# A banded attention stage turned by whole tiles: third turned bank, six probability buffers, first tile loaded in halves

**Profiler page.** The page is one execution under the profiler, slowest core; times in us unless marked ns, Lnnn a source line. Parts: engine busy times, 40 slices in busy tenths (PEclk is TensorE's granted clock), DMA queues, the critical chain, the costliest instruction groups (busy, mean ns, idle before and its releaser), DMA issues.

```text
span 505.3 us, 11541 instructions
## 1 busy us (share of the span) xinstructions
PE 494.9 (98%) x4047; PEld 436.7 (86%) x4047; DVE 352.2 (70%) x1045; ACT 214.8 (43%) x578; POOL 221.9 (44%) x292
## 2 busy tenths in 40 slices
PE   8899999999999999999999999999999999999995
PEld 6677777988998999989999899998899988999993
DVE  4999999636633788645888448884478864588843
ACT  4999999646524222333222342223422223322222
POOL 3989999843321233324333343333423332433333
PEclk9999999999999999999999999999999999999998
DMA  8477776930001200021000210002010002100021
GB/s 298 112 227 215 246 255 176 333 128 0 3 0 46 80 1 1 3 60 62 0 0 0 62 62 0 0 0 62 3 59 0 0 14 49 64 1 2 0 65 66
DMA packets 19150, 34.80 MB, mean 69 GB/s; under 512 B 2705, under 2 KB 3473, under 8 KB 19105
## 3 DMA queue, kind: packets, MB, share of 16 engines
q1 hardware_dynamic: 18160, 33.35, 20.7%
q10 hardware_dynamic: 432, 0.79, 0.4%
q0 software_dynamic: 512, 0.08, 0.1%
HBM read 25.47 MB, written 8.74 MB: 68 GB/s over the span
## 4 chain that ended last, share of the span: by engine, by line
PE 96%; DMA 1%; DVE 1%; issue 0%; POOL 0%; ACT 0%; DVEq 0%; ACTq 0%
PE bank L1112 14%; PE bank L1114 13%; PE bank L1113 13%; PE bank L1221 13%; PE bank L1222 13%; PE bank L1220 13%; PE both L1172 6%; PE bank L1148 6%; PE bank L1137 5%; DMA q_sb<-in_q 1%; POOL probs L447 0%; DVE both L992 0%; PE bank L1120 0%; PE both L1251 0%; DVE probs L778 0%
## 5 line engine op out<-in xcount | busy, mean ns | idle before, releaser
L503 POOL TENSOR_TENSOR g_hl<-g_tmp,g_hl 128x384 fp32r<-128x384 f32 x96 | 119.3, 1243 | 259.9 <-ACT g_hl L648 245.7
L642 ACT ACTIVATE g_tmp<-g_tmp 128x384 f32<-128x384 f32 x96 | 50.4, 524 | 210.0 <-DVE g_tmp L930 210.0
L1112 PE MATMUL bank<-xt_h,win_h 128*128 128x384 f32 x384 | 130.1, 339 | 0.4 <-issue 0.4
L1114 PE MATMUL bank<-xt_h,win_l 128*128 128x384 f32 x384 | 129.6, 337 | 0.0
L1113 PE MATMUL bank<-xt_l,win_h 128*128 128x384 f32 x384 | 129.0, 336 | 0.0
L1222 PE MATMUL bank<-wout_h,g_hl 128*128 128x512 f32 x288 | 113.7, 395 | 0.0
L1221 PE MATMUL bank<-wout_l,g_hl 128*128 128x512 f32 x288 | 113.6, 394 | 0.0
L1220 PE MATMUL bank<-wout_h,g_hl 128*128 128x512 f32 x288 | 112.7, 391 | 0.0
L930 DVE TENSOR_SCALAR g_tmp<-bank 128x384 f32<-128x384 f32 x96 | 53.0, 552 | 72.4 <-PE bank L1114 71.5
L841 DVE CUSTOM_DVE_ANT_0 both<-x_rows_sb,gates 128x512 f32<-128x512 f32 x90 | 96.6, 1115 | 0.0
L935 DVE TENSOR_TENSOR g_tmp<-bank,g_tmp 128x384 f32<-128x384 f32 x96 | 53.5, 558 | 50.6 <-ACT g_tmp L642 50.6
(11 more groups left out here) (85 smaller groups left out, 453.6 us busy)
## 6 DMA issues: line engine op xcount, KB each, us to landing
q_sb<-in_q SPq DMA_DIRECT2D x18, 256.0 KB, 4.0
v_sb<-in_v SPq DMA_DIRECT2D x18, 256.0 KB, 3.2
x_rows<-x_rows_sb SPq DMA_DIRECT2D x5, 769.5 KB, 5.6
k_sb<-in_k SPq DMA_DIRECT2D x15, 256.0 KB, 4.3
out<-x_rows_sb SPq DMA_DIRECT2D x5, 768.0 KB, 3.6
gates<-in_gs_rows SPq DMA_DIRECT2D x3, 768.0 KB, 4.9
win_raw<-in_w_in SPq DMA_DIRECT2D x8, 256.0 KB, 4.8
wout_raw<-in_w_out SPq DMA_DIRECT2D x8, 256.0 KB, 4.0
```

What stands on the lines that cost most here:

```text
L503: nc.gpsimd.tensor_tensor(g_hl[:, f % 4, 1, :], g_tmp[:, f % 2, :], g_hl[:, f % 4, 0, :].bitcast(F32), ALU.subtract).then_inc(s["g_lo"], 1)
L1112: pe.matmul(dst, ah, bh, start=(i == 0), stop=False)
L1114: last = pe.matmul(dst, al, bh, start=False, stop=end)
```

**Old kernel.**

| quantity | value |
|---|---|
| median of 3 runs (lowest to highest) | 505.48 us (504.42 to 508.71) |
| profiled execution: its time / its span | 507.04 us / 505.3 us |
| TensorE busy over the span, mean granted clock | 494.9 us (98%), 0.997 of full |
| chain that ended last | TensorE 96% |
| busy in 48 to 60 us: TensorE, VectorE, ScalarE, GpSimd | 12.00, 11.77, 11.72, 11.57 of 12.00 us |
| first scores begin / first turn begins / first mix begins | 5.06 / 11.14 / 14.95 us |
| first dense product begins | 88.94 us |
| longest waits of TensorE between 8 and 110 us | 1.0 us for GpSimd's division at 14.14, 0.76 us for the mixed copy at 24.92 |

**Computes.**

```python
scores = q @ k.T / 8; mask = (0 <= rel) & (rel < 128)        # rel = query - key position
scores = where(mask, scores - slope[h] * abs(rel), -1e9)
attn = exp(scores - max); x = (attn / (sum(attn) + 1e-9)) @ v
h = x @ w_in                                                  # 2304x512 @ 512x2048
g = where(h >= 1, h, where(h <= -1, 0, (h + 1)**2 / 4)); x = g @ w_out
computed = x @ w_skip > 0                                     # those rows get their best expert:
x[computed] += gate * (relu(x @ w1[e]) @ w2[e])
```

**Change tried.** Attention goes by 18 whole tiles instead of 36 halves. In iteration i TensorE does both halves' scores of tile i, both mixes of tile i-3 and all twelve turns of tile i-2. The turned blocks fill two whole banks and the second halves of the two mixed banks, so that four copies (512, 512, 256, 256 columns) carry them out, two by ScalarE and two by VectorE; one copy of 512 columns takes the mixed tile out. There are six buffers of probabilities and one of turned ones. GpSimd's splits of rows and weights move to every second step (the last weight block's lower part stands after step 34). The first tile's queries and keys come as two halves, and the keep-warm products are 23 ahead of the scores instead of 28, with none behind the second scores. The final interleaving has three mixes and two turns of whole tiles.

```diff
 HG = H // 2
 PAIRS = HG // 2
 NG = 2 * NT
-T_BACK, PV_BACK, MIX_BACK = 3, 4, 5
-PZ = 4
+T_BACK, V_BACK = 2, 3
+REST = 2
+PZ = 6
 VR = 4
 HQ = P // 2
 KW = P + HQ
@@ -53,7 +54,7 @@
 SEEN = ((1, (0, 1)), (2, (0, 1)), (0, (0,)), (3, (1,)))
 QK = 8
 LAG = 2
-WARM, WARM_ON = 28, 10
+WARM = 23
 
 
...
         def stage(i, lag):
 
-            return i - lag if 0 <= i - lag < NG else None
+            return i - lag if 0 <= i - lag < NT else None
+
+        def turned_bank(u, i, eng):
+
+            if i == 0:
+                after(eng, s["pv_done"], QUADS * (2 * u - 1))
+            else:
+                after(eng, s["pv_done"], QUADS * 2 * u)
+            if i < REST:
+                return probsT[:, DM * i:DM * i + DM], TURN[i][:, :]
+            o = DM * REST + 2 * P * (i - REST)
+            return probsT[:, o:o + 2 * P], MIXED[i - REST][:, 2 * P:4 * P]
 
         DOUBLES = (1, 2, 4)
...
         LOADED_AFTER = [(t, *QUARTERS[n], b) for n, t0 in enumerate((4, 8, 11, 14)) for b, t in enumerate(range(t0, t0 + 4))]
-        FIRST = {11 + 3 * j + k: (j, k) for j in range(TPC) for k in range(2)}
-        EARLY = {20 + 3 * b + k: (b, k) for b in range(4) for k in range(2)}
+        FIRST = {9 + 4 * j + 2 * k: (j, k) for j in range(TPC) for k in range(2)}
+        EARLY = {20 + 4 * b + 2 * k: (b, k) for b in range(4) for k in range(2)}
         BEGUN = 4
         WOVEN = {f: range(4 + 2 * f, 6 + 2 * f) for f in range(BEGUN)}
...
                 sp.wait_ge(s["gated"], r + 1)
                 sp.dma_start(xr_d[bass.ds(CT * r, CT), :].rearrange("(t p) d -> p t d", p=P), x_rows[:, :, :]).then_inc(s["x_stored"], 16)
 
-            load_queries(sp, 0, 0, KD, "qk_first")
+            load_queries(sp, 0, 0, PAIRS, "qk_first")
+            load_queries(sp, 0, PAIRS, KD, "qk_second")
             sp.dma_start(bias_start[:, 0, 0, :], base_d[:, 0, :]).then_inc(s["base_first"], 16)
             sp.dma_start(bias_late[:, 0, 0, :], base_d[:, 2, :]).then_inc(s["base_rest"], 16)
             load_queries(sp, 1, 0, KD, "qk_in1")
             sp.dma_start(cst[:, 0:P], cst_d[:, 0:P]).then_inc(s["cst_in"], 16)
-            load_queries(sp, 2, 0, KD, "qk_in2")
+            load_tile(2)
             load_values(0)
             load_tile(3)
...
 
-                g, turned = stage(i, 0), stage(i, T_BACK)
-                for h in range(HG):
-                    if g is not None:
-                        exps(g, h)
-                    if h == 0 and turned is not None:
-                        turned_out(turned)
+                turned = stage(i, T_BACK)
+                for half in range(2):
+                    for h in range(HG):
+                        exps(2 * i + half, h)
+                        if half == 1 and turned is not None:
+                            if h == 0:
+                                turned_first(turned)
+                            if h == HG - 2:
+                                turned_rest(turned)
 
             def split_upper(c, half):
...
+                    if g >= PZ:
+                        dve.wait_ge(s["pt_done"], (REST + 1) * ((g - PZ) // 2) + REST + g % 2)
                 if g == 2 and h == 0:
                     dve.wait_ge(s["base_rest"], 16)
...
+
+            def turned_rest(u):
+
+                dve.wait_ge(s["pt_done"], (REST + 1) * (u + 1))
+                out, turned = turned_bank(u, REST + 1, dve)
+                nc.vector.tensor_copy(out, turned).then_inc(s["pt_fourth"], 1)
+
+            def mixed_out(t):
+
+                dve.wait_ge(s["pv_done"], QUADS * 2 * (t + 1))
+                nc.vector.tensor_copy(xt_all[:, t, :, :].rearrange("p (z m) n -> p m z n", z=2),
+                                      both[:, :].rearrange("p (m z n) -> p m z n", m=2, n=P)[:, :, 0:2, :]).then_inc(s["xt_copied"], 2)
 
             def attention(i):
 
-                g, done, turned, mixed = (stage(i, lag) for lag in (0, 1, T_BACK, MIX_BACK))
-                if mixed is not None:
-                    mixed_out(mixed)
-                if g is not None:
-                    for h in range(HG):
-                        shift(g, h)
-                        if g == 1 and h == 0:
-                            first_denominators()
-                if done is not None:
-                    denominators(done)
+                t, before, mixed, turned = (stage(i, lag) for lag in (0, 1, V_BACK, T_BACK))
+                for h in range(HG):
+                    if h == PAIRS and before is not None:
+                        denominators(2 * before + 1)
+                    shift(2 * t, h)
+                for h in range(HG):
+                    shift(2 * t + 1, h)
+                    if t == 0 and h == 0:
+                        first_denominators()
+                    if h == HG - 2 and mixed is not None:
+                        mixed_out(mixed)
+                denominators(2 * t)
                 if turned is not None:
...
                     dve.wait_ge(s["cst_rest"], 16)
                     nc.vector.tensor_copy(upper[:, :], cst[:, P:2 * P]).then_inc(s["const_done"], 1)
                 attention(i)
-            mixed_out(NG - MIX_BACK)
             denominators(NG - 1)
             for f in range(BEGUN):
                 clip(0, f)
+                greater(0, f)
+                if f < V_BACK:
+                    mixed_out(NT - V_BACK + f)
                 if f < T_BACK:
-                    turned_out(NG - T_BACK + f)
-                    greater(0, f)
-                mixed_out(NG - PV_BACK + f)
-            greater(0, BEGUN - 1)
...
+                    half, m, b = n // (PAIRS * KB), n // KB % PAIRS, KB - 1 - n % KB
+                    i, o = P * n // DM, P * n % DM
+                    if n % (PAIRS * KB) == 0:
+                        pe.wait_ge(s["scaled"], HG * (2 * u + half + 1))
+                    if o == 0 and i < REST:
+                        after(pe, s[("pt_first", "pt_second")[i]], u)
+                    elif o == 0:
+                        after(pe, s["pt_third"], u)
+                        after(pe, s["pt_fourth"], u)
+                        after(pe, s["xt_copied"], 2 * u)
+                    dst = TURN[i][:, o:o + P] if i < REST else MIXED[o // (2 * P)][:, 2 * P + o % (2 * P):3 * P + o % (2 * P)]
+                    end = pe.transpose(dst, probs[:, (2 * u + half) % PZ, m, b].rearrange("p r n -> p (r n)"), ident)
+                    if o + P == DM:
+                        end.then_inc(s["pt_done"], 1)
 
             def mix(g):
 
-                t, half, z = g // 2, g % 2, g % 2
+                t, half = g // 2, g % 2
                 pe.wait_ge(s[f"v_in{t % VR}"], 16 * (t // VR + 1))
-                pe.wait_ge(s["pt_act"], g + 1)
-
-                after(pe, s["xt_copied"], g)
-
-                pe.wait_ge(s["pt_dve"], g + 1)
+                if half == 0:
+                    pe.wait_ge(s["pt_first"], t + 1)
+                    pe.wait_ge(s["pt_second"], t + 1)
+                    pe.wait_ge(s["pt_third"], t + 1)
+                    pe.wait_ge(s["pt_fourth"], t + 1)
+                    after(pe, s["xt_copied"], g)
                 for n, (j, met) in enumerate(SEEN):
                     block = max(BLOCKS * (t - 1) + j, 0)
                     for h in range(HG):
                         m, r = h // 2, h % 2
                         row = slice(HQ * r, HQ * r + HQ)
                         v_all = v_sb[row, block // BLOCKS % VR, block % BLOCKS, :]
-                        turned = probsT[row, z, m].rearrange("p (a n) -> p a n", n=KW)
-                        dst = MIXED[r][D * SIDE[h]:D * SIDE[h] + D, HQ * met[0]:HQ * met[-1] + HQ]
+                        o = KB * P * (PAIRS * half + m)
+                        turned = probsT[row, o:o + KB * P].rearrange("p (a n) -> p a n", n=KW)
+                        o = P * half + HQ * met[0]
+                        dst = MIXED[r][D * SIDE[h]:D * SIDE[h] + D, o:o + HQ * len(met)]
                         if len(met) == 2:
                             turned, dst = turned[:, :, P * (2 - j):P * (2 - j) + HQ], dst.rearrange("p (a n) -> p a n", n=HQ)
                         else:
@@ -1175,17 +1218,16 @@
 
             def attention(i):
 
-                g, turned, mixed = stage(i, 0), stage(i, T_BACK), stage(i, PV_BACK)
-                if g is not None:
-                    scores(g)
-                if g == 1:
-                    keep_warm(WARM_ON)
+                t, mixed, turned = stage(i, 0), stage(i, V_BACK), stage(i, T_BACK)
+                scores(2 * t)
+                scores(2 * t + 1)
+                if mixed is not None:
+                    mix(2 * mixed)
+                    mix(2 * mixed + 1)
                 if turned is not None:
                     if turned == 0:
                         pe.wait_ge(s["cst_in"], 16)
                     turn(turned)
-                if mixed is not None:
-                    mix(mixed)
...
                 attention(i)
 
             pe.wait_ge(s["shifted"], HG * (NG - 1))
```

(92 more changed lines are left out.)

**After the run.** Change in run time: +2.8%.

The changed kernel took 520.47 us, median of six runs (519.09 to 522.37), beside 505.58 us (504.42 to 508.71) for the kernel before: a ratio of 1.0284, 95% interval 1.0247 to 1.0321. The profiled execution took 520.62 us, its span is 518.9 us, 13.6 us longer than before. The median lies above the predicted 504.0 us and above the range from 499.5 to 507.5 us.

The account below looks back on a forecast made before the run. The first 89 us were taken as bound by four engines, all over 96% busy. Sum: 505.5 - 1.5 - 0.8 - 1.2 + 2.7 = 504.7, taken as 504.0 us for possibly larger gains from changes of kind; range 499.5 to 507.5.

Parts of the forecast that it names:

- filling the pipeline: At the start, first halves arrive some 0.5 us earlier and turns wait less for GpSimd: 0.5 to 1 us gained.
- waits within the stage: Waits of the table within the attention stage and small ones like them: about 2.4 us, perhaps half going away.
- wait of the first dense product for the weight block: At the attention stage's end, TensorE waits for GpSimd's four divisions and subtraction: nearly 3 us, 2.7 in the sum.
- The steady tile: VectorE's copies take 1.78 us a tile instead of 1.92: 4.43 to 4.5 us a tile, 1 to 2 us gained.
- about as long: Loop of scores, seven shifts, mixed copy and last turns matches the 4.43 to 4.5 us tile and allows no more.
- way to end slower: Turns into mixed banks wait 0.3 us for the mixed copy every tile; with the weight block's wait, 511 us.
- the 96%: In the first 89 us, TensorE, VectorE, ScalarE and GpSimd are all busy for more than 96% of the time.

**Why the prediction was wrong.**

The prediction expected 504.0 us, 1.5 us less than before; the change cost 14.9 us. The main cause: two single waits of TensorE that the new order made or lengthened, each with a stretch at 1.2 GHz behind it, and in every tile a wait of the last turns for the mixed copy. With the weight block split earlier, the cast of the constants moved four tiles back and the mixed copy moved up by two shifts, the kernel takes 508.2 us beside 506.8 us for the kernel before, a ratio of 1.0031 (1.0018 to 1.0044) instead of 1.0284 (1.0247 to 1.0321).

Where the time went, from the rows of the two traces:

| part | forecast, us | measured, us |
|---|---|---|
| filling the pipeline, to the start of the fifth tile (21.85 us; the kernel before stood there at 20.24 with a mix of half a tile in place of a scores of half a tile) | -0.8 | +1.6 |
| waits within the stage, above all the cast of the constants: 8.26 + 6.85 us for two iterations instead of 2 x 4.93 (2.9 of wait, 2.4 of half clock), less 0.7 for the shorter wait of before | -1.2 | +4.6 |
| 14 tiles at 4.93 us instead of 4.69 | -1.5 | +3.4 |
| wait of the first dense product for the weight block | +2.7 | +2.9 |
| half clock behind it | no term | +1.5 |
| sum (the spans differ by 13.6) | -0.8 | +14.0 |

**The steady tile: the step that failed first.** The prediction took 4.43 to 4.5 us a tile, from VectorE's shorter copies, and said that the loop of scores, seven shifts, mixed copy and last turns was "about as long", without a sum for it. It is longer, and it is what set the tile. In one tile of the trace VectorE begins 1.21 us behind the first score (0.77 us is only the time in which a half's scores are issued), needs 2.31 us for seven shifts and the sums and 0.69 us for the copy, and TensorE starts the next tile 0.70 us after that, behind the hand-over and the last four turns: 4.91 us. The two copies of 512 columns were sized well (0.68 and 0.69 us against 0.68 from the slope of the narrower ones), and TensorE's own work did shrink by some 0.1 us a tile (4.91 less the wait of 0.46 is 4.45, against 4.57), as fewer changes of kind would have it, though no run tries these alone. But an engine's total does not give the tile when the loop through two engines is longer than either. The prediction's way to end slower named this very wait, with 0.3 us a tile against 0.46 measured, and gave it too little weight: the 511 us that it worked out lie outside its own range. With the copy moved up by two shifts the kernel took 517.6 us, the wait is gone and a tile takes 4.75 us: still more than before, as by the order of the rows the mixes then wait for VectorE's second turned copy. Nor were all engines full through the first 89 us, as the prediction had it: the 96% are those of 48 to 60 us, and over 24 to 84 us TensorE, VectorE, ScalarE and GpSimd were busy for 98, 95, 94 and 92%.

The Trainium skill, on the page "PSUM — Partial Sum Buffer", section "PSUM bank collisions raise a hardware error", says that TensorE and VectorE may not be in the same bank and the same 32 partitions at once, even in different columns. By that rule the last turns, put into the mixed banks' free halves, have to wait for the copy out of the other halves. No kernel here left the wait out, so no run shows the collision.

**The waits of before: half of them were to go away.** The 0.76 us wait of the kernel before, which its profile gives to the mixed copy, was the cast of the constants ahead of that copy: VectorE stood 0.77 us for the load. The prediction looked at the engine named last and not at what held that engine. By whole tiles the load goes out 1.9 us later, for it queues behind a value load that waits for the mixes of the first tile, and VectorE arrives 0.7 us sooner: 3.0 us of wait for VectorE, 3.35 us for TensorE, and behind them a half clock that cost 2.4 us more. The prediction had no term for the clock. With the cast alone moved four tiles later the kernel took 516.5 us, and the ratio fell from 1.0284 to 1.0179 (1.0148 to 1.021).

**The weight block: right, and mis-sized by what follows it.** The prediction put the wait at nearly 3 us and took 2.7 into the sum; it measured 2.9 us. What the sum lacked is the half clock from 99.9 to 103.6 us, 1.5 us more. With 24 unused products put into the wait, the dense product began as late as before (99.17 against 99.06 us), but the clock did not fall, and product and mix took 3.75 instead of 5.29 us. With the block alone split earlier the kernel took 514.9 us.

The Trainium skill, on the page "TensorE: Matmul & The Clock Gate", section "What's actually happening", says that the clock of the array is halved or given back by how busy it has been. The traces agree: the granted clock was 0.50 behind either pause (28.5 to 35 and 100 to 103 us), and 1.00 where the second was filled or either was taken away.

**The start: 0.5 to 1 us were to be gained, 1.6 us were lost.** The scores begin at 3.88 instead of 5.06 us, but the first shift begins at 6.86 against 6.88 us, since the bias arrives later (6.29 against 5.20 us) behind the extra load; with the first tile whole it arrived at 5.24 us. Then the deeper order fills more slowly: mixes begin at 18.49 instead of 14.95 us, behind a wait of 1.0 us for a copy of ScalarE. With the first tile whole again and the clock full from 8 to 12 us (0.61 in the changed kernel), the turns of the third tile begin at 24.95 us against 24.65, and the kernel took 518.9 us, a ratio of 1.0224 (1.0193 to 1.0256) that overlaps the 1.0247 to 1.0321 of the changed kernel: the halves are not at fault. What remains with the two waits and the mixed copy mended, 1.4 us, was not taken apart further.

**What to carry to other kernels.**

When several engines are full to 96%, follow one datum around its loop through all of them, and add hand-overs and everything that stands in front of the copy on its engine; here the loop, not the busiest engine, gave the period. When work is moved to coarser steps, look at each one-off (a load, a cast, a split) that is tied to a step: its place in time moves too, and here a pause of some 3 us on TensorE cost half to four fifths as much again in the half clock behind it (1.5 us behind one of 2.9 us, 2.4 us behind the other). A short wait in the trace before is a lead: find what held the engine that it names, before counting on it to go away.

**What was not expected of the hardware.**

The half clock stays while TensorE works: in the changed kernel it was 0.50 from 28.5 to 35 us, with TensorE busy for 5.91 of these 6.50 us. Its length differs between profiled executions with nearly the same pause: with the weight block split earlier, which changes nothing at that place, it was 0.50 from 28.5 to 31.5 us and 1.00 from 32 us on, and the two iterations there took 14.0 us instead of 15.1. So two kernels can differ by a microsecond here for no reason of their own.
